# The opening of an attention and two-layer network kernel: one tile's operands moved to own memory, the load order changed, the first product with w_in done pass by pass

## The edit

Tile 2's operands get memory of their own (`early2`), so their loads wait for nothing; they are issued behind two weight pieces and v, and behind four weight pieces. Tile 2 and tile 3 are no longer side by side with tile 1, so each score product of 256 columns is issued as two of 128 (even keys, odd keys). The first tile's product with w_in runs first all passes with the hi part of w_in, for both halves of the columns, and then all with its lo part. GpSimd makes the lo part of pieces 0 and 1 in four instructions of 256 columns. The rows of key positions (`C_KEYS`) move to the end of the constants and are loaded apart, later, from 64 partitions; loads of v and of tile 3 change their places.

```diff
-C_IDENT, C_OWNQ, C_OWNK, C_PREVK, C_KEYS = 0, 128, 256, 384, 512
-C_POWER = C_KEYS + 2 * P
+C_IDENT, C_OWNQ, C_OWNK, C_PREVK, C_POWER = 0, 128, 256, 384, 512
...
+C_KEYS = C_GAIN + C1
+C_COLS = C_KEYS + 2 * P
...
+        early2 = [at(f"early2_{g}", OUT1 + 40960 + 4096 * g, [P, 8, P]) for g in range(2)]
...
             def load_early(t, g):
-                n, into = t % 2, early[g]
-                wait(sp, scores_ready, 2 * (t - 1) + g + 1 if t > 1 else 0)
-                into = into[:, 0:E_MASK, :] if n == 0 else into[:, E_MASK + 1:E_SLOTS, :]
-                sp.dma_start(into.rearrange("p s k -> p (s k)"), early_d[t - 1, g]).then_inc(early_in[n][g], 16)
+                if t == 3:
+                    sp.wait_ge(scores_ready, 2 + g + 1)
+                into = (None, early[g][:, E_MASK + 1:E_SLOTS, :], early2[g], early[g][:, 0:E_MASK, :])[t]
+                sp.dma_start(into.rearrange("p s k -> p (s k)"), early_d[t - 1, g]).then_inc(early_in[t][g], 16)
...
-                sp.dma_start(const[:, :], const_d).then_inc(const_in, 16)
+                sp.dma_start(const[:, 0:C_KEYS], const_d[:, 0:C_KEYS]).then_inc(const_in, 16)
                 load_early(1, 0)
                 load_early(1, 1)
                 load_piece(0)
                 load_piece(1)
                 load_v(0, 0)
+                load_early(2, 0)
                 load_piece(2)
-                load_early(2, 0)
                 load_piece(3)
+                load_early(2, 1)
+                load_v(1, 1)
+                sp.dma_start(const[HD:P, C_KEYS:C_COLS], const_d[HD:P, C_KEYS:C_COLS]).then_inc(keys_in, 16)
                 load_piece(4)
-                load_early(2, 1)
-                load_piece(5)
                 for g in range(2):
                     load_last_k(g)
+                load_piece(5)
+                load_early(3, 0)
+                load_early(3, 1)
                 load_piece(6)
-                load_v(1, 1)
-                load_early(3, 0)
                 load_piece(7)
-                load_early(3, 1)
...
             def early_scores(a, g):
...
+                    other = early[g][:, E_MASK + 1:E_SLOTS, :] if a == 2 else early[g][:, 0:E_MASK, :]
+                    of_odd = [n - E_MASK - 1 for n in (E_Q[1][i], E_K[1][i])]
+                    queries = early2[g][:, E_Q[0][i], :] if a == 2 else other[:, of_odd[0], :]
+                    for odd in range(2):
+                        keys = early2[g][:, E_K[0][i], :] if odd == 0 else other[:, of_odd[1], :]
+                        last = mm(at[:, odd * P:(odd + 1) * P], queries, keys, start=True, stop=True)
...
+            def first_pass(c, l, r, n):
+
+                return mm(ps_h[:, n, :], xt[l][:, c, :], win[r][:, c, n * 512:(n + 1) * 512],
+                          start=c == 0 and l == 0 and r == 0, stop=c == CM - 1 and r == 1)
+
+            def first_of_hi(chunks):
+
+                for c in chunks:
+                    pe.wait_ge(win_hi, c + 1)
+                    for l in range(2):
+                        if c == 0 and l == 1:
+                            pe.wait_ge(x_done, 1)
+                        for n in range(2):
+                            first_pass(c, l, 0, n)
+
+            def first_of_lo():
+
+                for n in range(2):
+                    for c in range(CM):
+                        if n == 0:
+                            pe.wait_ge(*win_lo(c))
+                        last = first_pass(c, 0, 1, n)
+                    last.then_inc(h_ready, 1)
...
                 early_scores(2, 0)
                 pe.wait_ge(selected, 4)
-                hidden(0, 0, 0, range(0, 1))
+                pe.wait_ge(x_hi, 1)
+                first_of_hi(range(0, 2))
                 transpose_probs(1, 0)
-                hidden(0, 0, 0, range(1, CM))
-                hidden(0, 1, 0)
+                first_of_hi(range(2, CM))
+                first_of_lo()
                 transpose_probs(1, 1)
...
-                    nc.gpsimd.tensor_tensor(win[1][:, n, :], src, win[0][:, n, :],
-                                            ALU.subtract).then_inc(win_lo_pool, 1)
+                    for i in range(0, PIECE, 256):
+                        cols = slice(i, i + 256)
+                        last = nc.gpsimd.tensor_tensor(win[1][:, n, cols], src[:, cols], win[0][:, n, cols], ALU.subtract)
+                    last.then_inc(win_lo_pool, 1)
...
                 pool.wait_ge(probs_ready, 4)
+                pool.wait_ge(keys_in, 16)
                 put_positions(0)
```

More of the change, by code:

```diff
@@ L79 @@
 C_GAIN = C_POWER + 1
-C_COLS = C_GAIN + C1
+C_KEYS = C_GAIN + C1
+C_COLS = C_KEYS + 2 * P
 def wait(eng, semaphore, value):
@@ L191, in st_out @@
             return st_odd[PAIRS.index(n) % 2] if c % 2 else st_even[j]
-        const_in = sem("const_in")
+        const_in, keys_in = sem("const_in"), sem("keys_in")
         stage_in = [sem(f"stage_in{n}") for n in range(STAGES)]
-        early_in = [[sem(f"early_in{n}{g}") for g in range(2)] for n in range(2)]
+        early_in = [[sem(f"early_in{n}{g}") for g in range(2)] for n in range(EARLY)]
         qk_in = [sem(f"qk_in{n}") for n in range(2)]
@@ L569, in early_scores @@
                 u = 2 * a + g
-                pe.wait_ge(early_in[a % 2][g], 16 * (a // 2 + 1))
-                wait(pe, selected, u if u > 4 else u - 1)
+                pe.wait_ge(early_in[a][g], 16)
+                pe.wait_ge(selected, u if u > 4 else u - 1)
                 into = ps_h if a < 2 and g else scores
@@ L574, in early_scores @@
                     at = into[:, i // 2, i % 2 * 256:(i % 2 + 1) * 256]
-                    even, odd = E_K[0][i], E_K[1][i]
-                    keys = early[g][:, even:odd + 1:odd - even, :]
-                    last = mm(at, early[g][:, E_Q[a % 2][i], :], keys, start=True, stop=True)
+                    if a == 1:
+                        even, odd = E_K[0][i], E_K[1][i]
+                        keys = early[g][:, even:odd + 1:odd - even, :]
+                        last = mm(at, early[g][:, E_Q[1][i], :], keys, start=True, stop=True)
+                        continue
+                    other = early[g][:, E_MASK + 1:E_SLOTS, :] if a == 2 else early[g][:, 0:E_MASK, :]
[4 more added lines that the diff above has]
+                        last = mm(at[:, odd * P:(odd + 1) * P], queries, keys, start=True, stop=True)
                 last.then_inc(scores_ready, 1)
@@ L633, in attend, with hidden @@
                 last.then_inc(x_ready, 1)
-            def hidden(t, n, odd, chunks=range(CM)):
-                if n == 0 and chunks[0] == 0:
+            def first_pass(c, l, r, n):
[16 more added lines that the diff above has]
+                    last.then_inc(h_ready, 1)
+            def hidden(t, n, odd):
+                if n == 0:
                     pe.wait_ge(x_done, t + 1)
                     wait(pe, solu_done, t)
-                for c in chunks:
-                    if is_at(t, 0) and n == 0:
-                        pe.wait_ge(*win_lo(c))
+                for c in range(CM):
                     for k, (l, r) in enumerate(PASSES):
@@ L645, in hidden @@
                                   start=c == 0 and k == 0, stop=c == CM - 1 and k == 2)
-                if chunks[-1] == CM - 1:
-                    last.then_inc(h_ready, 1)
+                last.then_inc(h_ready, 1)
             def transpose_ln(t, h, odd):
```

## The program it belongs to

```python
# q, k, v: (4, 8, 576, 64); causal attention with a window of 128 and a linear bias per head
scores = where(mask, q @ k.T / 8 - slope * |rel|, -1e9)
attn   = softmax(scores);  x = (attn @ v) as (2304, 512)
# first layer: w_in (512, 1024), w_out (1024, 512)
h = x @ w_in;  solu = h * softmax(h)
x = ((solu - mean) / sqrt(var + 1e-6) * g_ln) @ w_out
# second layer: w_gate, w_val (512, 1536), w_out (1536, 512)
g = x @ w_gate
out = (g * sigmoid(g) * (x @ w_val)) @ w_out
```

## Baseline

| what | value |
|---|---|
| time, median of three | 717.57 us (717.0 to 719.32) |
| the profiled execution's own time | 717.54 us |
| its span in the profile | 715.6 us |
| TensorE matmul (PE) busy | 708.2 us, 99% |
| TensorE weight load (PEld) busy | 678.1 us, 95% |
| VectorE (DVE) busy | 477.4 us, 67% |
| ScalarE (ACT) busy | 410.4 us, 57% |
| GpSimd (POOL) busy | 391.2 us, 55% |
| granted TensorE clock | 1.0 of full speed |

### Profiler output for the unedited kernel

The page is one execution under the profiler, slowest core; times in us unless marked ns, Lnnn a source line. Parts: engine busy times, 40 slices in busy tenths (PEclk is TensorE's granted clock), DMA queues, the critical chain, the costliest instruction groups (busy, mean ns, idle before and its releaser), DMA issues.

```text
span 715.6 us, 12902 instructions
## 1 busy us (share of the span) xinstructions
PE 708.2 (99%) x4718; PEld 678.1 (95%) x4718; DVE 477.4 (67%) x848; ACT 410.4 (57%) x842; POOL 391.2 (55%) x400
## 2 busy tenths in 40 slices
PE   8999999999999999999999999999999999999998
PEld 7879999999999998999999999999999999999998
DVE  5987777767777777746966554645555699754650
ACT  6997777677777776674634343344433487245340
POOL 3785554544455455885848976849566947300000
PEclk9999999999999999999999999999999999999999
DMA  8826654655555435224223423505226765896812
GB/s 321 293 104 220 218 210 177 201 197 207 194 177 189 177 133 179 84 95 154 89 104 107 168 95 107 184 30 185 85 101 243 266 231 193 319 324 207 278 67 89
DMA packets 57562, 125.25 MB, mean 175 GB/s; under 512 B 4768, under 2 KB 31136, under 8 KB 57504
## 3 DMA queue, kind: packets, MB, share of 16 engines
q1 hardware_dynamic: 55392, 121.33, 48.3%
q10 hardware_dynamic: 2112, 3.15, 1.3%
HBM read 75.04 MB, written 34.21 MB: 153 GB/s over the span
## 4 chain that ended last, share of the span: by engine, by line
PE 94%; DMA 3%; DVE 2%; ACT 0%; issue 0%; POOL 0%; SPq 0%; POOLq 0%
PE banks L693 37%; PE banks L854 18%; PE banks L679 15%; PE banks L644 12%; PE banks L630 4%; DMA early<-in_early 2%; PE banks L665 2%; PE banks L596 2%; PE banks L597 2%; PE banks L615 1%; PE banks L577 1%; DMA ln_bits<-solu 1%; PE banks L613 0%; DVE stats L1260 0%; PE banks L663 0%
## 5 line engine op out<-in xcount | busy, mean ns | idle before, releaser
L693 PE MATMUL banks<-xs_hi,w_hi 128*128 128x384 f32 x504 | 169.5, 336 | 0.0
L693 PE MATMUL banks<-xs_hi,w_lo 128*128 128x384 f32 x504 | 169.3, 336 | 0.0
L693 PE MATMUL banks<-xs_lo,w_hi 128*128 128x384 f32 x504 | 169.1, 336 | 0.0
L693 PEld LDWEIGHTS banks<-xs_hi,w_hi 128*128 128x128 f32 x504 | 94.7, 188 | 0.5 <-DVE xs_lo L1291 0.3
L693 PEld LDWEIGHTS banks<-xs_lo,w_hi 128*128 128x128 f32 x504 | 94.7, 188 | 0.0
L693 PEld LDWEIGHTS banks<-xs_hi,w_lo 128*128 128x128 f32 x504 | 94.7, 188 | 0.0
L679 PE MATMUL banks<-lnt_hi,wout_hi 128*128 128x256 f32 (+1 forms) x288 | 85.2, 296 | 0.0
L854 PE MATMUL banks<-lot_hi,wo_hi 128*128 128x384 f32 x252 | 84.7, 336 | 0.0
L854 PE MATMUL banks<-lot_hi,wo_lo 128*128 128x384 f32 x252 | 84.5, 335 | 0.0
L854 PE MATMUL banks<-lot_lo,wo_hi 128*128 128x384 f32 x252 | 84.4, 335 | 0.0
L872 ACT ACTIVATE g_sum<-banks 128x384 f32<-128x384 f32 x84 | 41.2, 490 | 74.6 <-PE banks L693 58.5
(11 more groups left out here) (116 smaller groups left out, 1723.4 us busy)
## 6 DMA issues: line engine op xcount, KB each, us to landing
lot_raw<-unit_scratch SPq DMA_DIRECT2D x63, 384.0 KB, 4.7
qk_raw<-in_qk SPq DMA_DIRECT2D x28, 768.0 KB, 4.1
unit_scratch<-st_sums SPq DMA_DIRECT2D x18, 576.0 KB, 4.8
ln_bits<-solu SPq DMA_DIRECT2D x30, 256.0 KB, 2.5
fold_bits<-fold SPq DMA_DIRECT2D x28, 256.0 KB, 2.3
unit_scratch<-st_even SPq DMA_DIRECT2D x18, 384.0 KB, 2.5
unit_scratch<-st_odd SPq DMA_DIRECT2D x18, 384.0 KB, 3.2
w_raw<-in_wb SPq DMA_DIRECT2D x12, 512.0 KB, 3.5
```

What stands on the lines that cost most here:

```text
L693: last = mm(ps[n % 2], w_of[l][:, k * P:(k + 1) * P], x_of[r][:, k * HALF:(k + 1) * HALF], start=start and k == 0 and i == 0, stop=k == 1 ...
```

## On the chip

The edit hardly moved the run time (+0.43%).

The changed kernel takes 721.38 us (median of 6 executions, 719.99 to 721.92), the kernel before 717.68 us beside it: a ratio of 1.0043, with a 95% interval of 1.0028 to 1.0058. So it is slower by 3 to 4 us, or 0.4%. Timed once more, in six further executions, it gave 720.54 us and a ratio of 1.0032 (1.0017 to 1.0048).

The account below looks back on a forecast made before the run. The prediction took TensorE to bound the kernel, busy 708.2 of 715.6 us. Taking 1.5 us off for two waits and adding about 0.7 us for four calls made it 0.8 us faster: 716.8 us, range 715.4 to 718.3.

Parts of the forecast that it names:

- in pieces of 256 columns the stall should fall to about 0.6 us: VectorE's 4-element instruction, 1.42 us beside GpSimd's pieces, delays x's lo part; cutting those pieces should shorten its stall to 0.6 us.
- 1.23 and 0.36 us: TensorE's waits for tile 2's first load and, in the first product with w_in, for a lo piece; at most 1.6 us winnable.
- The change should take away nearly all of both: TensorE's waits of 1.23 us for tile 2's load and 0.36 us for a lo piece nearly vanish; 1.5 us taken off.
- a later wait of TensorE for VectorE, 1.08 us at 43.33 us: VectorE is nearly full up to 43 us, but TensorE releases its work, so it should move along.
- Four calls cost about 0.7 us: Scores of tiles 2 and 3 as sixteen half-width products, about 1.9 us against 1.75 for eight; 0.7 us added on TensorE.
- 12 small products in a row: Twelve products of 128 columns took 1.50 us, about 0.12 us each; basis for sixteen taking about 1.9 us.
- The sum of 0.8 us faster: Whole kernel: 1.5 us off for TensorE's two waits, about 0.7 us added by four calls.
- The way named for the other side: Weight piece 5 loads behind about 700 KB more; GpSimd's gain on it precedes tile 2's scaled probabilities; it may come 2 us late.
- The forecast of 718.5 us for the losing side: If weight piece 5 comes 2 us late, TensorE loses what it won and 1 us more, giving 718.5 us.

## Looking back

### Why the prediction was wrong

The prediction said 0.8 us faster, 716.8 us, and at most 718.3. The kernel became slower: 721.38 against 717.68 us, 1.0043 (1.0028 to 1.0058).

**The main cause is the cut of GpSimd's lo pieces of w_in into instructions of 256 columns.** With the pieces whole again and all else changed, the kernel took 717.97 us beside 718.24 before (1.000, interval 0.9991 to 1.001); with the cut alone in the kernel before it took 720.98 us (1.0038, interval 1.0027 to 1.005). So undoing the cut alone removes the loss, and making it alone brings it (1.0038 against 1.0043, within their intervals).

**The step that failed** is the one where the prediction read a 1.42 us stall of a small VectorE instruction beside GpSimd's pieces, and held that "in pieces of 256 columns the stall should fall to about 0.6 us". The stall did fall, to 0.39 us. But the step looked at VectorE's side only and took GpSimd's side as free, and it was not:

- The cut has a price of its own. Undisturbed, eight instructions took 5.55 us, where two took 4.68: 0.87 us more for the same elements, or 0.15 us for each of the six instructions added.
- The lengthened work then met VectorE's two lo pieces of w_in. GpSimd's last instruction took 1.71 instead of 0.73 us and the scaling of tile 1's probabilities 2.01 instead of 1.04 us, 1.0 us each. When VectorE's pieces were held back until the scaling was done, both stalls vanished and the time was 719.22 us (1.0009, interval 0.9999 to 1.0019).
- The saved stall itself helped the two to meet. VectorE was free sooner, so its pieces began 4.54 us after GpSimd's first lo instruction (18.36 less 13.82 us) and no longer 5.41 us after it (18.61 less 13.20). GpSimd's own work there took 4.68 us before the cut and 5.55 undisturbed after it. So VectorE used to come behind that work and now came before its end.
- The sum for the scaling's end, 19.24 us before and 22.33 after: 0.6 us from a later start of that execution, 0.9 from the cut, 1.95 from the stalls, less 0.3 of a gap that GpSimd no longer had; 3.1 us.

This matches the Trainium skill, page "SBUF — State Buffer", section "Who interferes with whom", which says that a VectorE instruction with two SBUF inputs contends with a GpSimd instruction that reads SBUF. By the same page of the Trainium skill, section "SBUF: two separate sides", whichever of the two starts first holds the shared ports for its whole instruction. The traces agree: 1.0 us was lost twice where the two met, and nothing once they were kept apart. They also show what that makes of a cut: at the boundary between GpSimd's seventh and eighth short instruction, the waiting VectorE piece of some 1.1 us got in.

**Why that reached TensorE.** The transposes of tile 1's probabilities stood in TensorE's fixed order in front of the second half of the first product. The prediction sized only waits that were there, 1.23 and 0.36 us, and not how near the next one was: before, the scaling was done at 19.24 us and the transposes started at 19.59, so there were 0.35 us to spare for a delay of 3. In the changed kernel TensorE came there at 20.12 us and stood for 2.27 us.

In the profiled execution it next ran for some 3.4 us at 1.2 instead of 2.4 GHz. The stretch from GpSimd's first lo instruction to the transposes behind the first product took 14.32 us there, and 12.77 in another execution of the same kernel that kept 2.4 GHz. By the mean clock, ten of twelve executions had such a fall. Its part in the end time is not settled. When the wait was filled with products of zeros, the clock held, but the time was 720.05 us beside 720.54 unfilled, not the 1.7 us less that the rows of the slow stretch promised.

**The other steps of the prediction:**

- "The change should take away nearly all of both" waits of TensorE: right, neither wait is in the trace after. That a later wait of TensorE for VectorE, 1.08 us at 43.33 us, would move along without growing was right too: it is 1.03 us at 46.50.
- "Four calls cost about 0.7 us" for the score products cut in two: too much. In the chain of waits sixteen halves take 1.79 us and eight whole ones took 1.73: 0.06 us a call, 0.24 in all. The estimate came from 12 small products in a row, whose total of 1.50 us holds the tail of the last one. It was also set against 1.75 us for eight whole products, where the row named for it says 1.89; and four times the difference of 1.9 and 1.75 is 0.6 us, not 0.7.
- The sum of 0.8 us faster for the rest of the change: with whole pieces the same stretch was 0.56 us shorter than before (11.29 against 11.85), but the time was only 0.3 us less, which is within the noise. Part of the gain went into a wait of 0.64 us for x's lo part, since without the cut the small VectorE instruction stalls again, now for 1.60 us.
- The way named for the other side, weight piece 5 landing late in front of tile 2's scaling: it did land later, and GpSimd stood for it 0.95 us, but off the path: afterwards it still had to wait 2.31 us more for VectorE. The forecast of 718.5 us for the losing side named the right engine, but what held it was no load.

A small part came later. With the cut, TensorE also waits 0.2 to 0.7 us, once, for a transfer of the probabilities into `fold_bits`; there is no such wait in the kernel before, in the one with whole pieces, or in the one with VectorE held back. That it follows from GpSimd's delay is argued from this, not tried by itself.

### What to carry to other kernels

An instruction that holds up another engine can be cut, but price the cut on its own engine, with what it adds for each instruction and who gets in at the new boundaries, before counting the stall it saves; the engine that is freed starts its next work sooner, and that may be what gets in. Look then for what stands next in that engine's list and how much it has to spare: 0.35 us was the number in the old trace that warned of this result. And when several small things change at once, one of them, undone alone and done alone, can carry all of the difference.

### What the runs showed of the hardware that had not been expected

- A GpSimd subtraction of 128 x 256 took 0.73 us (0.69 from start to start), one of 128 x 1024 took 2.36 us. Eight short ones undisturbed took 19% more than two long ones (5.55 against 4.68 us).
- A VectorE instruction on 4 elements per partition, 0.16 us when alone, took 1.42 and 1.60 us beside GpSimd instructions of 1024 columns, 0.39 us beside those of 256, and 1.00 us beside the scaling of 512. Its end falls together with the end of GpSimd's instruction each time.
- The same kernel, with the same wait of TensorE (2.27 and 2.29 us), kept 2.4 GHz in one execution and fell to 1.2 GHz in another. The fall came about 1 us after work had begun again, not in the wait. A wait of 2.82 us with the cut alone left the clock at 1.00. With VectorE's pieces held back, a wait of 1.47 us for a first load (and one of 0.42 us shortly before it) was followed, from 0.4 us after work had begun again, by some 3.4 us at 1.2 GHz.
